# Expert 0's first 256 places from the lists of four chunks instead of five

## The edit

The early lists hold the chunks 0 to 3 (before: 0 to 4). The entries of expert 0 are read ahead of the weight loads; GpSimd gathers after four chunks and lists chunks 4 and 5 behind the gather; the sum of what expert 0 has so far (`seen_sum`) moves into the last chunk's products, and `bump` with it; the transposes of the gathered tiles move from the sixth group of x2 tile 2 to the second group of x2 tile 1, and the copies that follow them move forward too.

```diff
@@ -301,7 +301,7 @@
         s_oout, s_odone = sem("s_oout"), sem("s_odone")


-        SEEN_AT = (NC_ - 1) * (M3 * E_ + 15)
+        SEEN_AT = (NC_ - 2) * (M3 * E_ + 15)

         block = ctx.enter_context(nc.Block())

@@ -453,10 +453,10 @@
                                  ).then_inc(done, 16)

             sp.wait_ge(s_x, NC_ * KD)
+            sp.wait_ge(s_listed, 16 * (NC_ - 2) * M3)
+            load_first(0, EARLY_M)
             load_e1(0)
             load_e2(0)
-            sp.wait_ge(s_listed, 16 * (NC_ - 1) * M3)
-            load_first(0, EARLY_M)
             store_x2(NC_ - 1)
             sp.wait_ge(s_listed, 16 * NC_ * M3)
             load_first(EARLY_M, M3)
@@ -608,7 +608,7 @@
                 nc.gpsimd.sem_inc(s_entryfree, 1)

             nc.gpsimd.sem_inc(s_entryfree, 1)
-            with po.Fori(0, NC_ - 1) as c:
+            with po.Fori(0, NC_ - 2) as c:
                 list_chunk(c)

             def gather(m):
@@ -618,16 +618,18 @@
                 ).then_inc(s_xg[m], 16)

             for m in range(M3):
-                po.wait_ge(s_stored[m], 16 * (NC_ - 1) + 16)
+                po.wait_ge(s_stored[m], 16 * (NC_ - 2) + 16)
+            po.wait_ge(s_x, NC_ * KD)
             for m in range(EARLY_M):
                 chain.link(nc.gpsimd.memset(xg[m][:], 0.0))
             po.wait_ge(s_eg, 16)
             for m in range(EARLY_M):
                 nc.gpsimd.indirect_dma_start(
-                    out=xg[m][:], out_offset=None, in_=x2_d[0:N - C, :],
+                    out=xg[m][:], out_offset=None, in_=x2_d[0:N - 2 * C, :],
                     in_offset=bass.IndirectOffsetOnAxis(ap=entry_g[:, m, 0:1], axis=0),
-                    bounds_check=N - C - 1, oob_is_err=False).then_inc(s_xg[m], 16)
-            list_chunk(NC_ - 1)
+                    bounds_check=N - 2 * C - 1, oob_is_err=False).then_inc(s_xg[m], 16)
+            for c in range(NC_ - 2, NC_):
+                list_chunk(c)
             for m in range(M3):
                 po.wait_ge(s_stored[m], 16 * NC_ + 16)
             po.wait_ge(s_eg, 32)
@@ -822,9 +824,13 @@
                 if w == 1:
                     mm.then_inc(s_ab, 1)

-            def products(c):
+            def products(c, last=False):

                 for f in range(KF):
+                    if last and f == 2:
+                        pe.wait_ge(s_entry, c - 1)
+                        pe.wait_ge(s_route, SEEN_AT)
+                        seen_sum(32, s_sofar, ())
                     pe.wait_ge(s_abfree, c * KF + f + 1)
                     for w in range(2):
                         product_half(c, f, w, x_s)
@@ -937,25 +943,22 @@


             LAST = NC_ - 1
-            products(LAST)
+            products(LAST, last=True)
             for m in range(M3):
                 pe.wait_ge(s_x2free, LAST * M3 + m + 1)
             ranks(LAST - 1)
             for f in range(KF):
                 pe.wait_ge(s_p, LAST * KF + f + 3)
                 x2_tile(f, 0)
-            pe.wait_ge(s_entry, LAST)
-            pe.wait_ge(s_route, SEEN_AT)
-            seen_sum(32, s_sofar, ())
+            pe.wait_ge(s_abfree, NC_ * KF + 2)
             for f in range(KF):
                 x2_tile(f, 1)
-            pe.wait_ge(s_abfree, NC_ * KF + 2)
+                if f == 1:
+                    to_columns(0, range(EARLY_M))
             for f in range(KF):
                 x2_tile(f, 2)
                 if f == 3:
                     x2_columns(0, 1)
-                if f == 5:
-                    to_columns(0, range(EARLY_M))
             pe.wait_ge(s_wg, 32)
             x2_logits(0, 1)
             pe.wait_ge(s_e1, KD)
@@ -1255,9 +1258,9 @@
             act.wait_ge(s_p, NC_ * KF + 2)
             e1_hi(0)
             copy_x2(LAST, 0)
+            tokens_hi(0, range(EARLY_M))
             copy_x2(LAST, 1)
             x2_columns(0)
-            tokens_hi(0, range(EARLY_M))
             copy_x2(LAST, 2)
             for f in range(KFF):
                 hidden_hi(0, f, 0, EARLY)
@@ -1548,6 +1551,7 @@
                 chunk(c)
                 chain.leave(NC_ - 2)
             LAST = NC_ - 1
+            assert chain.turn * chain.per + chain.before + chain.steps == SEEN_AT
             PER_F = M3 * E_ // (KF - 2)
             turns = [(m, e) for e in range(E_) for m in range(M3)]
             for m in range(M3):
@@ -1558,12 +1562,16 @@
                     product_lo(LAST, f - 1)
                 for m, e in turns[f * PER_F:(f + 1) * PER_F]:
                     chain.link(logit(m, e))
+                if f == 3:
+                    dve.wait_ge(s_sofar, 1)
+                    chain.link(ts(bump[:], ps[:, 7, 32:33], -1.0, float(EARLY), ALU.mult, ALU.add))
+                    chain.link(ts(bump[:], bump[:], 0.0, None, ALU.max))
+                    chain.link(tt(list_at[:, 0:1], list_at[:, 0:1], bump[:], ALU.add))
                 if f == KF - 2:
                     choose_top(LAST - 1)
             product_lo(LAST, KF - 1)
             choose_gate(LAST - 1)
             entries(LAST - 1)
-            assert chain.turn * chain.per + chain.before + chain.steps == SEEN_AT
             e1_lo(0)

             def tokens_lo(e, tiles=range(M3)):
@@ -1579,14 +1587,10 @@
                     h_s[:, HI, f, c0:c0 + width].bitcast(F32), ALU.max, ALU.subtract).then_inc(s_hfree, 1)

             nc.vector.sem_inc(s_hfree, 2)
+            tokens_lo(0, range(EARLY_M))
             dve.wait_ge(s_x2free, NC_ * M3 + 1)
             for e in range(E_):
                 chain.link(logit(0, e))
-            dve.wait_ge(s_sofar, 1)
-            chain.link(ts(bump[:], ps[:, 7, 32:33], -1.0, float(EARLY), ALU.mult, ALU.add))
-            chain.link(ts(bump[:], bump[:], 0.0, None, ALU.max))
-            chain.link(tt(list_at[:, 0:1], list_at[:, 0:1], bump[:], ALU.add))
-            tokens_lo(0, range(EARLY_M))
             for n in range(2):
                 dve.wait_ge(s_logit, n + 1)
                 nc.vector.tensor_copy(logits[:, 1 + n, :], ps[:, 5 + n, 0:E_]).then_inc(s_lgfree, 1)
```

## The program it belongs to

```python
a = x @ w1; b = x @ w2
x2 = (a * b @ w3) @ w_out                 # 2304 x 512
logits = x2 @ w_gate                      # 8 experts
expert_idx = np.argmax(logits, axis=1)
for e in range(8):                        # each token goes to one expert
    xe = x2[expert_idx == e]
    out[expert_idx == e] = gate * (np.maximum(xe @ ew1[e], 0) @ ew2[e])
```

## The kernel as it stood

| | |
|---|---|
| time, median of 3 | 710.36 us |
| the profiled execution's own time | 715.3 us |
| its span | 713.5 us |
| TensorE matmul busy | 686.0 us (96%) |
| VectorE, ScalarE, GpSimd busy | 399.2, 271.0, 168.0 us |
| granted TensorE clock, mean | 0.986 |
| weight loads of an expert, 2 MB each, median to landing | 8.3 us |

### Profiler output for the unedited kernel

One profiled execution on the slowest core, in us unless ns is written; L12 is line 12 of the kernel. 1 busy time (PEld: TensorE's weight loads), 2 busy tenths in 40 slices (PEclk: granted clock), 3 DMA queues, 4 the chain that ended last, 5 costly groups with the idle time before them and its releaser, 6 DMA issues.

```text
span 713.5 us, 16243 instructions
## 1 busy us (share of the span) xinstructions
PE 686.0 (96%) x6093; PEld 615.8 (86%) x6094; DVE 399.2 (56%) x952; ACT 271.0 (38%) x600; POOL 168.0 (24%) x181
## 2 busy tenths in 40 slices
PE   5999999899999999999999999789999999999996
PEld 4777777799899899898998997769889989889894
DVE  6667766742157367367376487332646657365370
ACT  5556655542212122122122223323536556355341
POOL 3787776230000100100100003121411311302011
PEclk9999999899999999999999999899999999999999
DMA  9888776800310200300200800108465576465311
GB/s 283 230 233 235 224 196 173 219 12 0 120 45 1 32 13 0 44 0 0 44 0 0 259 22 30 46 15 281 128 225 195 159 258 208 157 236 189 120 41 38
DMA packets 46489, 84.00 MB, mean 118 GB/s; under 512 B 10830, under 2 KB 21072, under 8 KB 46320
## 3 DMA queue, kind: packets, MB, share of 16 engines
q1 hardware_dynamic: 41952, 72.26, 33.8%
q0 software_dynamic: 4496, 11.18, 5.0%
HBM read 73.83 MB, written 11.18 MB: 119 GB/s over the span
## 4 chain that ended last, share of the span: by engine, by line
PE 90%; DMA 3%; DVE 3%; issue 2%; POOL 1%; ACT 1%; DVEq 0%; POOLq 0%
PE ps L820 28%; PE ps L925 16%; PE ps L933 14%; PE ps L858 12%; PE ps L696 7%; PE ps L759 3%; PE ps L721 2%; PE ps L738 2%; PE ps L742 2%; PE ps L771 2%; PE ps L711 1%; PE ps L917 1%; DMA expert_lists<-entry,slot 1%; DMA xg<-x_rows,entry_g 1%; DMA entry_g<-expert_lists 1%
## 5 line engine op out<-in xcount | busy, mean ns | idle before, releaser
L820 PE MATMUL ps<-x_s,w_s 128*128 128x384 f32 x1152 | 202.2, 335 | 0.0
L820 PEld LDWEIGHTS ps<-x_s,w_s 128*128 128x128 f32 x1152 | 200.3, 188 | 0.6 <-issue 0.2
L925 PE MATMUL ps<-x_s,w_s 128*128 128x256 f32 (+3 forms) x864 | 120.8, 300 | 2.0 <-DVE w_s L1313 1.1
L925 PEld LDWEIGHTS ps<-x_s,w_s 128*128 128x128 f32 x864 | 119.4, 190 | 3.2 <-issue 1.5
L933 PE MATMUL ps<-w_s,h_s 128*128 128x512 f32 x504 | 118.0, 394 | 0.0
L933 PEld LDWEIGHTS ps<-w_s,h_s 128*128 128x128 f32 x504 | 94.7, 190 | 19.4
L858 PE MATMUL ps<-w3o_s,h_s 128*128 128x512 f32 x432 | 102.1, 395 | 0.0
L858 PEld LDWEIGHTS ps<-w3o_s,h_s 128*128 128x128 f32 x432 | 81.2, 190 | 16.4
L1466 DVE CUSTOM_DVE_ANT_0 junk<-x_sb,wg 128x512 f32<-128x512 f32 x128 | 88.3, 690 | 4.1 <-DVE logits L1466 1.3
L604 POOL DMA_INDIRECT expert_lists<-entry,slot x18 | 20.6, 1146 | 289.1 <-DVE slot L1502 285.4
L1459 DVE TENSOR_TENSOR p_sb<-a_sb,ps 128x384 f32<-128x384 f32 x48 | 26.6, 554 | 108.3 <-ACT a_sb L1170 106.0
(11 more groups left out here) (141 smaller groups left out, 653.8 us busy)
## 6 DMA issues: line engine op xcount, KB each, us to landing
e_raw<-in_ew SPq DMA_DIRECT2D x16, 2048.0 KB, 8.3
qk_b<-in_qk SPq DMA_DIRECT2D x16, 582.0 KB, 4.5
v_b<-in_v SPq DMA_DIRECT2D x16, 288.0 KB
x_rows<-x_sb SPq DMA_DIRECT2D x18, 256.0 KB, 5.4
w_r<-in_w3t SPq DMA_DIRECT2D x16, 256.0 KB, 3.5
vw_b<-in_vwin SPq DMA_DIRECT2D x16, 240.0 KB, 3.4
vw_b<-in_vwin SPq DMA_DIRECT2D x16, 192.0 KB, 3.9
w_r<-in_wo SPq DMA_DIRECT2D x8, 256.0 KB, 5.4
```

Source lines behind the costliest of these rows:

```text
L820: mm = nc.tensor.matmul(ps[:, 2 * (f % 2) + w, 0:C], w_s[:, s, col:col + P], xs[:, r, k, :], start=(k == 0 and n == 0), stop=(k == KD - 1 ...
L925: mm = nc.tensor.matmul(ps[:, f % 2, 0:width], w_s[:, s, k * FF + f * P:k * FF + (f + 1) * P], x_s[:, r, k, c0:c0 + width], start=(k == 0 ...
```

## A guess before measuring

The prediction took TensorE as the bound at the seam between the first layer's last chunk and expert 0. 710.4 - 5.05 = 705.3 us; it predicted 705.2 us, range 702.5 to 709.3.

## On the chip

Faster: a run takes 1.2% less time than it did.

The kernel after takes 703.08 us (median of 4 runs, 701.12 to 707.61) against 711.12 us before (median of 4, 709.22 to 715.61). The ratio is 0.9879, 95% interval 0.984 to 0.9918: it is faster, by about 8 us; the interval holds 1%, so whether it is by more than 1% is open.

The account below looks back on a forecast made before the run.

Parts of the forecast that it names:

- within 1%: Whole kernel: outcome class for a time within 1% of the kernel before, given a chance of 0.80.
- the class that was given 0.15: Whole kernel: outcome class for a kernel faster by over 1%, given a chance of 0.15.
- What is taken off the path is 4.65 + 0.40 = 5.05 us.: Last x2 tile, before expert 0: TensorE's waits for the first two gathered tiles vanish, 5.05 us gained.
- TensorE asks near 436 us, the tiles are there at about 408 us.: Last x2 stage: expert 0's gathered tiles land before TensorE asks, after eight of 24 groups, some 25 us to spare.
- The moved sum: Sum placed inside the last chunk's products: its entries were ready at 390.5 us, so it should not stall.
- The second gather moves with them, its wait stays but the 5 us are kept.: Expert 0's first hidden tiles: the gather landing at 481.89 us moves forward too; its wait stays, 5 us kept.
- The overflow block: Appended if expert 0's padded count passes 384: weight loads of 2 x 8.3 us, matmuls, scatter; about 740 us.

## Afterwards

### Why the prediction was right, and where it was too small

The main cause is the one forecast. Before the change TensorE stood still for 4.65 + 0.40 = 5.05 us in the last x2 stage, for the rows of expert 0 whose list waited for five chunks. With lists of four chunks the second gather was issued at 402.46 us, and TensorE came for its rows at 435.42 us without waiting. With only the transposes and their copies put back to their old place, and everything else of the change kept, the kernel took 0.9888 of the time before (0.9839 to 0.9937), against 0.9879 (0.984 to 0.9918) for the whole change, and its stretch from the last x2 stage to expert 0's first hidden tile was as short, 18.60 against 18.61 us: the early list and gather are the cause, the new order is not. With a wait of 3.62 us put back into that place of the changed kernel, the time was again that of the kernel before (1.0002, 0.9964 to 1.0039).

The forecast of 705.2 us with a range of 702.5 to 709.3 us holds the measured 703.08 us. The gain was 8.0 us (5.8 to 11.4 us by the interval of the ratio) where 5.05 us were forecast, and the chance of 0.80 for "within 1%" was too sure: the measured gain is 1.2%, in the class that was given 0.15, though its interval holds 1%.

- *"What is taken off the path is 4.65 + 0.40 = 5.05 us."* The mechanism was right, the term was mis-sized. That stretch shrank from 26.53 to 18.61 us, by 7.92 us. Beside the idle, TensorE ran the work behind the wait at a granted clock of 0.50, from 449.16 to 454.14 us: transposes, six x2 matmuls and logits took 2.61 us more than the same work after the change. The prediction had no term for this. Another execution with nearly the same wait, of the kernel before with matmuls added further on, lost 1.85 us there beyond its idle.
- *The half clock comes with the idle.* With the wait of 3.62 us put into the changed kernel, all lists still early, the clock fell to 0.50 and the stretch grew by 5.43 us. With the wait before the change filled with matmuls that nobody reads, the clock stayed at 1.00 and the stretch fell by 2.28 us to 24.25 us.
- *How much of it reaches the whole time is not settled.* With the wait before the change filled, alone and together with the later wait for expert 0's third tile, the time was 1.001 and 1.0004 of that before (each good to 0.2 to 0.4%), where 0.996 to 0.997 and 0.993 to 0.996 were expected. A gain of the stretch can be lost again in that later wait, which ends with a chain of transfers that took 14.88 to 16.66 us in the profiles. Up to the third tile the change was worth 7.29 us in the profiles before and after, and 5.33 us where the later wait was filled in both kernels; the times there differ by 7.31 us, good to 2.3 us, which holds either. So the idle of 5.05 us is shown to come off the path; the first comparison points to more than that, and how much of the 1.8 to 2.6 us of half clock comes off with it is open.
- *"TensorE asks near 436 us, the tiles are there at about 408 us."* It asked at 435.42 us, behind ten of the 24 matmul groups of the stage (30 matmuls, three a group) and not behind eight as was said. The tiles were there at 407.9 and 408.9 us, in part by luck: the slots were written at 389.62 us, a little before the 390.5 us assumed, and the two gathers took 7.3 and 6.4 us to land, where they had taken 3.4 and 3.6 us before. The moved sum did not stall the products, as forecast.
- *"The second gather moves with them, its wait stays but the 5 us are kept."* It held: its tile came at 474.59 us instead of 482.03 us, with a wait of 3.39 us instead of 2.77 us. From the first hidden tile to the end the two profiles differ by 0.37 us.
- *The overflow block*, the way to slower at about 740 us, did not come: the profile after has as many matmuls as before, 6093, and none behind the last expert.

### What to carry to other kernels

Where a chain of small transfers (write a list, read it, gather by it: 17.9 us here) feeds the engine that bounds the kernel, see whether its input can be cut off one stage earlier; a list that is not complete, with the rest handled in a part that is late anyway, took the whole wait away. Price a wait of TensorE by the granted clock of the rows behind it as well as by its idle time: here 5.05 us of idle came with 2.6 us more for the work behind it, 4.73 us with 1.85 us and 3.62 us with 1.81 us. Then follow the gain to the next wait of the same engine: what a stretch gains counts only as far as the transfers that this next wait ends with come earlier too. A filler that keeps the clock up is no substitute for removing the wait: it gained at most 2.3 us in the stretch and nothing that could be measured in the whole.

### What was not expected of the hardware

Behind the same kind of wait, the clock fell and rose at different moments from one execution to the next: 0.50 for about 5 us behind 4.65 us, but 0.60 to 0.62, a mean of the two levels, over 4.35 us behind 4.19 us. The largest case is the kernel before with the first wait filled: behind a wait of 3.31 us for expert 0's third tile, 22 us of busy work ran at 0.50 to 0.52. A shorter wait was followed by it, too: with only the transposes put back, the wait for the third tile was 1.90 us, and the clock was 0.50 from 477.72 to 479.72 us, 2 us behind it. Behind the changed kernel's remaining wait of 3.39 us it fell as well:

```profile
471.20:475.20 4.00, 0.61 (x4) 0.64 (x4) 0.00 (x0) 0.00 (x0) 0.98 (x1) 0.93 0.23 66
475.20:477.20 2.00, 2.00 (x8) 1.61 (x7) 0.69 (x1) 0.76 (x2) 0.00 (x0) 0.50 0.60 90
477.20:479.20 2.00, 2.00 (x14) 1.81 (x13) 0.00 (x0) 1.20 (x2) 1.67 (x2) 0.79 0.98 385
479.20:481.20 2.00, 2.00 (x20) 2.00 (x20) 0.32 (x2) 0.56 (x2) 1.22 (x2) 1.00 1.02 420
```

These are windows of the kernel after, from the start of that wait: 0.50 in the second, 1.00 again in the fourth. And all four kernels with matmuls added at one place had a gap of 0.55 to 0.98 us, with no releaser in the profile, some 200 us later, which no other profile has; its cause is open.
